# Moving block maxima, V additions and two low-part splits inside the queues of a fused attention, MLP and routed-expert kernel

## The chip, the cores and the metric

The kernel runs on one core of a Trainium2 chip. A time is the device time of one execution in microseconds. Engines: TensorE (PE), VectorE (DVE), ScalarE (ACT), GpSimd (POOL) and the sync engine (SP), which here issues nearly all DMAs. Each engine runs its own queue of instructions strictly in order and waits at semaphores.

## The reference

Three parts follow one another. Attention over 2 batches, 8 heads, 768 positions, 64 per head: each query sees the keys less than 16 positions away, and 24 block keys (the maximum of each 32 keys) with the block mean of V as their values:

```python
k_sum = k.reshape(B, H, nb, block, D).max(axis=3)
v_sum = v.reshape(B, H, nb, block, D).mean(axis=3)
scores_l = scale * np.matmul(q, k.transpose(0, 1, 3, 2))
scores_s = scale * np.einsum('bhsd,bhnd->bhsn', q, k_sum) + np.log(block)
a = softmax(concat([where(|i-j| < 16, scores_l, -1e9), scores_s]))
attn = np.matmul(a, np.concatenate([v, v_sum], axis=2))
```

Then a GELU-like MLP, 1536 tokens, 512 to 2048 to 512, `h * sigmoid(1.702 h)`, and a layer of 8 experts (512 to 1024 to 512, ReLU) of which each token takes one, chosen by a gate.

## The kernel before

**Groups.** Attention is cut into 24 groups of 64 queries (12 per batch). Groups 0 to 11 (the first batch) run in a loop of 12 rounds (`for i in range(FAST)`), each engine with its own order. Groups 12 to 23 run beside the MLP, whose 48 steps (3 chunks of 512 tokens, 16 hidden blocks of 128) are the second loop, `step(n)`. In step n TensorE does the hidden block n, then attention work `beside(n)`, then the output projection of block n-1, then `behind(n)`.

**Operands in two parts.** fp32 products are formed from high and low parts, so x, wi, wo and the hidden g are each split: ScalarE casts the high part (`context_high`, L629; wi L634; wo L638; g L689) and VectorE subtracts it for the low part (`context_low`, L873; wi L912; wo L917; g L967). A product is three matmuls of 128x512 (L1246).

**A group's path.** GpSimd copies the window of keys and the block keys (`keys_of`, L487 and L489); TensorE multiplies (scores, L1304); VectorE scales and masks (`score`, L883) and takes the maximum (L891); ScalarE takes the exponent of half of it with the maximum as bias (L616), GpSimd subtracts the maximum from the other half (L495) and ScalarE does its exponent (L619); VectorE sums, adds a guard and inverts (L897, L902, L908); GpSimd multiplies (`normalise`, L502); TensorE turns the weights (L1313), ScalarE copies them out (L624), and TensorE multiplies with the V window (context, L1324). In round i stand scores i, turn i-3, context i-4; the queries are turned on TensorE (L1240) for two groups at a time and copied by ScalarE (L608).

**Block means.** The means of V are matmuls (L1280) into PSUM. ScalarE copies them to `vsum` in round 2 (L659), SP then writes them into all four V windows (`load_sums`, L347) before it issues the next queries, windows and weights. The first context waits for that (`sums_in`). For the second batch GpSimd first adds the two V rows of a partition in place (`add_rows`, L509, three times, in steps 1, 2 and 3), and three matmuls (L1285) behind step 6 use them.

**Late keys.** The keys of the second batch (`LATE_KEYS = {0: 3, 1: 4, 2: 5}`: step to third) are turned by TensorE in halves, copied by ScalarE (L603) and VectorE (L855), and VectorE takes their block maxima right behind each half (L865), two of them for each third. The first half of the first third stands ahead of step 0. GpSimd copies keys of group 12 in step 3, TensorE takes its scores in step 4. In VectorE's step the order is: low wi of n+1, statistics of a group, gf (L965) and g_lo, score, low part of a context, maximum, late keys, low wo of n+1.

**The end of the rounds.** In round 11 VectorE does the score of group 11, low part of group 6, maximum, low part of group 7. The first hidden block on TensorE waits for low part 7 (`xlo_ok`).

Of the kernel before, what the change touches and what calls it, by code (L numbers as in the profile page):

```python
# [15 lines left out]
def attention_gelu_ffn_routed_experts(nc, q, k, v, w_in, w_out, w_gate, w1, w2, out):  # L16
# [18 lines left out]
    ST = S // P  # L35
# [14 lines left out]
    FAST = GB  # L50
    DEEP = 2 * TPC
# [19 lines left out]
    with ctx:  # L71
# [152 lines left out]
        def after(eng, what, n):  # L224

            if not isinstance(n, int) or n > 0:
                eng.wait_ge(what, n)
# [48 lines left out]
        LATE_KEYS = {0: 3, 1: 4, 2: 5}  # L276
# [5 lines left out]
        def by_act_keys(first):  # L282
            return 3 * ST // 2 if first else 3 * ST // 2 + 2 * ST

        def by_dve_keys(first):
            return ST // 2 if first else ST // 2 + 2 * ST
# [146 lines left out]
        def _(pool):  # L433
# [71 lines left out]
            def add_rows(n):  # L505

                buf = n - ST // 2
                pool.wait_ge(v_in[buf], 32)
                pool.tensor_tensor(vst[:, buf, :, 0:D], vst[:, buf, :, 0:D], vst[:, buf, :, D:2 * D],  # L509
                                   ALU.add).then_inc(va_ok, 1)  # L510
# [10 lines left out]
            for n in range(2 * NF):  # L521
                if score_group(n - 1) is not None:
                    subtract_max(score_group(n - 1))
                if query_group(n) is not None:
                    keys_of(query_group(n))
                if score_group(n - 1) is not None:
                    normalise(score_group(n - 1))
                if n in (1, 2, 3):
                    add_rows(ST // 2 + n - 1)

# [52 lines left out]
        def _(act):  # L585
# [19 lines left out]
            def query(p, bank):  # L605
                act.wait_ge(tq_ps, p + 1)
                after(act, s_ps, 2 * p - 2)
                act.copy(qT[:, p % 2, :, :], ps[:, bank, :].rearrange("p (a s) -> p a s", s=P)).then_inc(qt_ok, 1)  # L608

            def exponent(g):  # L610
                u = g % 2
                by = by_act(g)
                act.wait_ge(mx_ok, g + 1)
                after(act, pn_ok, g - 1)
                for a in range(by):
                    act.activation(ex[:, u, a, :], sc[:, u, a, :], ACT.Exp, bias=mx[:, u, a:a + 1],  # L616
                                   accum_out=sm[:, u, a:a + 1])
                act.wait_ge(sub_ok, g + 1)
                act.activation(ex[:, u, by:, :], sc[:, u, by:, :], ACT.Exp).then_inc(ex_ok, 1)  # L619
# [24 lines left out]
            for i in range(FAST):  # L644
                if i == FAST - 3:
                    split_in(0)
                if i == FAST - 2:
                    split_out(0)
                if i >= 5:
                    context_high(i - 5, 5 + (i - 5) % 2)  # L650
                if i == FAST - 1:
                    context_high(DEEP - 1, 6)
                if i >= 3:
                    turned_weights(i - 3, 3 + (i - 3) % 2)
                if i % 2 == 0 and 2 <= i < FAST - 2:
                    query(i // 2 + 1, 0)
                if i == 2:
                    act.wait_ge(vs_ps, ST)
                    act.copy(vsum[LOC:KEYS, :], ps[0:NSUM, 7, :]).then_inc(vs_sb, 1)  # L659
                exponent(i)  # L660
                if i == 0:
                    query(1, 0)
# [170 lines left out]
        def _(dve):  # L833
# [14 lines left out]
            def late_keys(n, half):  # L848
                at = ST // 2 + 2 * (n - ST // 2) + half
                pairs = range(2 * half, 2 * half + 2)  # L850
                dve.wait_ge(kt_ps, at + 1)
                dve.wait_ge(kc_ok, 2 * FAST)
                for e in range(2):
                    dst, src = turned_keys(n, 1, e, late_bank(at), pairs)
                    dve.tensor_copy(dst, src).then_inc(ktv_sb, 1)  # L855
                late = 2 * (at + 1 - ST // 2)
                block_max(n, pairs, by_act_keys(True) + late, by_dve_keys(True) + late)

            def block_max(n, pairs, by_act, by_dve):
                b, i = divmod(n, ST // 2)  # L860
                dve.wait_ge(kt_sb, by_act)
                dve.wait_ge(ktv_sb, by_dve)
                at = PAD + n * STRETCH
                per = STRETCH // BLK
                dve.tensor_reduce(ksum[:, b, pairs.start:pairs.stop, per * i:per * i + per],  # L865
                                  kT[:, pairs.start:pairs.stop, at:at + STRETCH].rearrange("p a (n s) -> p a n s", s=BLK),
                                  AX, ALU.max).then_inc(ks_done, 1)
# [8 lines left out]
            def score(g, bank, at):  # L876
                u, t = g % 2, g % GB
                kind = (t > 0) + (t == GB - 1)
                dve.wait_ge(s_ps, g + 1)
                if g == 0:  # L880
                    dve.wait_ge(cst, 1)
                after(dve, ex_ok, g - 1)
                dve.scalar_tensor_tensor(  # L883
                    sc[:, u, :, :].rearrange("p (e a) k -> p e (a k)", e=2), ps[:, bank:bank + 2, at:at + 2 * KEYS], SCALE,
                    mask[:, kind:kind + 1, :].broadcast_to([P, 2, 2 * KEYS]), ALU.mult, ALU.add
                ).then_inc(s_sb, 1)
# [37 lines left out]
            key_max(1)  # L924
            key_max(2)
            for i in range(FAST):
                score(i, 1, 0)
                if i == FAST - 1:
                    context_low(i - 5, 5 + (i - 5) % 2)
                    maximum(i)  # L930
                    context_low(DEEP - 1, 6)
                if i >= 1:
                    total(i - 1)
                if i < FAST - 1:
                    maximum(i)
                if i >= 1:
                    guarded(i - 1)
                if 5 <= i < FAST - 1:
                    context_low(i - 5, 5 + (i - 5) % 2)
                if i >= 1:  # L940
                    inverse(i - 1)
                if i == FAST - 3:
                    split_in(0)
                if i == FAST - 2:
                    split_out(0)
# [4 lines left out]
            def step(n):  # L950
                u, (c, f) = n % 2, divmod(n, NF)
                if n < STEPS:
                    if n + 1 < STEPS:
                        split_in(n + 1)
                    if score_group(n - 1) is not None:
                        total(score_group(n - 1))
                        guarded(score_group(n - 1))
                        inverse(score_group(n - 1))
                    if n == LOGIT_SLOT + 3:
                        dve.wait_ge(lg_ps, 1)  # L960
                        dve.tensor_copy(logits[:, 0:TPC, :], ps[:, 6, 0:TPC * E].rearrange("p (i e) -> p i e", e=E)
                                        ).then_inc(lg_sb, 1)
                    dve.wait_ge(sig_ok, n + 1)
                    after(dve, gh_ok, n - 1)
                    dve.tensor_tensor(gf[:, u, :], ps[:, u, :], sig[:, u, :], ALU.mult).then_inc(gf_ok, 1)  # L965
                    dve.wait_ge(gh_ok, n + 1)
                    dve.tensor_tensor(g_lo[:, u, :], gf[:, u, :], g_hi[:, u, :].bitcast(F32),  # L967
                                      ALU.subtract).then_inc(gl_ok, 1)
                if score_group(n) is not None:
                    score(score_group(n), 6, CH // 2)  # L970
                if context_group(n) is not None:
                    context_low(context_group(n), 7)
                if score_group(n) is not None:
                    maximum(score_group(n))
                if n in LATE_KEYS:
                    if n > 0:
                        late_keys(LATE_KEYS[n], 0)
                    late_keys(LATE_KEYS[n], 1)
                if f == 0 and c >= 1:
                    dve.wait_ge(o_done, c * NF)  # L980
                    if c >= 2:
                        dve.wait_ge(x2_st, 16 * TPC * (c - 1))
                        dve.wait_ge(gt_ps, TPC * (c - 1))
                    for a in range(2, 4):
                        dve.tensor_copy(x2[:, a, :], ps[:, 2 + a, :]).then_inc(x2v_ok, 1)
                if n + 1 < STEPS:
                    split_out(n + 1)
                if c == NC_ - 1:
                    prepare(f)
# [671 lines left out]
```

## Time and profile before

| | |
|---|---|
| time, median of 3 runs | 571.1 us (568.21 to 571.71) |
| the profiled execution | 569.81 us, span 568.1 us |
| granted TensorE clock, mean | 0.994 |
| busy: PE, DVE, ACT, POOL | 536.6, 323.7, 291.6, 129.8 us |

Read it from the top: TensorE is busy for 94% of the span, so the others matter where TensorE waits for them. The clock is near full, with one stretch of half clock early on. All times in the rows below are microseconds from the start of the span.

### The profile page before, as it was taken

Reading aid. Unit: us, or ns where it says so; the run is one execution under the profiler, and the core shown is the slowest. Engines: PE = TensorE matmul, PEld = TensorE weight load, DVE = VectorE, ACT = ScalarE, POOL = GpSimd, SP = SyncE. Lnnn points to the kernel's source line nnn. Section 1 sums busy time; section 2 is a strip of 40 time slices with the busy share of each in tenths; the row PEclk is TensorE's granted clock in tenths of the full one; section 3 lists DMA queues with packets and bytes.
Section 4 is the critical chain, followed back from the end, with each engine's and each line's share of the span. In section 5 each row is a group of like instructions: output and inputs, shape, how many; then the busy total and the mean of one; then the engine's idle time right before and its main releaser. Section 6 shows DMA issues by size and latency. Waiting matters only on the chain.

```text
span 568.1 us, 10015 instructions
## 1 busy us (share of the span) xinstructions
PE 536.6 (94%) x3192; PEld 425.2 (75%) x3193; DVE 323.7 (57%) x533; ACT 291.6 (51%) x482; POOL 129.8 (23%) x194
## 2 busy tenths in 40 slices
PE   5698899999999999999999999989999999999994
PEld 4366686888877778878878888667788888888873
DVE  4678866576666666655456666685544221147621
ACT  4588556677777666644534555415444222246420
POOL 5674232132322222100000000013322121124211
PEclk9989999999999999999999999999999999999998
DMA  9979962533434332223424910219826211117300
GB/s 236 155 175 253 259 143 71 140 92 103 108 121 130 89 87 76 74 87 100 148 80 184 308 59 1 75 33 346 326 64 270 78 37 55 37 39 254 120 19 24
DMA packets 88747, 71.79 MB, mean 126 GB/s; under 512 B 34439, under 2 KB 71303, under 8 KB 88712
## 3 DMA queue, kind: packets, MB, share of 16 engines
q1 hardware_dynamic: 85112, 63.21, 38.8%
q0 software_dynamic: 2560, 7.61, 3.9%
q10 hardware_dynamic: 1040, 0.52, 0.3%
q8 instruction: 20, 0.33, 0.3%
q14 instruction: 15, 0.12, 0.1%
HBM read 64.63 MB, written 7.08 MB: 126 GB/s over the span
## 4 chain that ended last, share of the span: by engine, by line
PE 79%; DVE 6%; DMA 4%; SPq 3%; issue 3%; ACT 3%; ACTq 0%; POOL 0%; DVEq 0%; POOLq 0%
PE ps L1246 42%; PE ps L1563 9%; PE ps L1534 8%; PE ps L1240 5%; PE ps L1568 4%; PE ps L1541 4%; DMA over_xlo<-in_moe_w_dram 2%; PE ps L1324 2%; PE ps L1304 2%; PE ps L1313 1%; SPq L320 1%; DMA qst<-in_q_dram 1%; DVE gf L965 1%; SPq L307 1%; DVE sc L883 1%
## 5 line engine op out<-in xcount | busy, mean ns | idle before, releaser
L1246 PE MATMUL ps<-wo_hi,g_hi 128*128 128x512 f32 x192 | 78.4, 408 | 0.0
L1246 PE MATMUL ps<-xhi,wi_hi 128*128 128x512 f32 x192 | 76.4, 398 | 1.1 <-DVE xlo L873 1.1
L1246 PE MATMUL ps<-wo_hi,g_lo 128*128 128x512 f32 x192 | 75.2, 392 | 0.0
L1246 PE MATMUL ps<-xhi,wi_lo 128*128 128x512 f32 x192 | 75.0, 391 | 0.0
L1246 PE MATMUL ps<-wo_lo,g_hi 128*128 128x512 f32 x192 | 74.8, 390 | 0.0
L1246 PE MATMUL ps<-xlo,wi_hi 128*128 128x512 f32 x192 | 74.8, 389 | 0.0
L1534 PE MATMUL ps<-w1s,xs_hi 128*128 (+1 forms) x240 | 61.5, 397 | 2.0 <-issue 1.9
L917 DVE TENSOR_TENSOR wo_lo<-wo,wo_hi 128x512 fp32r<-128x512 f32 x48 | 42.9, 894 | 22.2 <-ACT wo_hi L638 20.9
L965 DVE TENSOR_TENSOR gf<-ps,sig 128x512 f32<-128x512 f32 x48 | 33.2, 691 | 35.5 <-ACT sig L681 35.4
L967 DVE TENSOR_TENSOR g_lo<-gf,g_hi 128x512 fp32r<-128x512 f32 x48 | 34.1, 711 | 32.9 <-ACT g_hi L689 32.9
L1534 PEld LDWEIGHTS ps<-w1s,xs_hi 128*128 128x128 f32 x240 | 43.8, 188 | 11.7 <-issue 3.3
L1563 PE MATMUL ps<-w_hi,hT_hi 128*128 (+1 forms) x120 | 48.9, 407 | 1.3 <-ACT hT_hi L766 1.3
L681 ACT ACTIVATE sig<-ps 128x512 f32<-128x512 f32 x48 | 28.7, 598 | 39.0 <-PE ps L1246 38.9
L766 ACT CAST hT_hi<-ps 128x1024 fp32r<-128x1024 f32 x14 | 14.2, 1014 | 66.0 <-PE ps L1240 66.0
L1563 PE MATMUL ps<-w_lo,hT_hi 128*128 (+1 forms) x120 | 47.5, 396 | 0.0
L689 ACT CAST g_hi<-gf 128x512 fp32r<-128x512 f32 x48 | 29.8, 621 | 33.8 <-DVE gf L965 33.8
L495 POOL TENSOR_TENSOR sc<-sc,mx 128x240 f32<-128x240 f32 (+1 forms) x24 | 18.9, 786 | 110.2 <-DVE mx L891 108.8
L1246 PEld LDWEIGHTS ps<-xhi,wi_hi 128*128 128x128 f32 x192 | 36.0, 188 | 10.2 <-issue 3.0
L1246 PEld LDWEIGHTS ps<-wo_hi,g_hi 128*128 128x128 f32 x192 | 36.0, 188 | 9.2 <-issue 2.7
L1246 PEld LDWEIGHTS ps<-wo_hi,g_lo 128*128 128x128 f32 x192 | 36.0, 188 | 8.1
L1246 PEld LDWEIGHTS ps<-xhi,wi_lo 128*128 128x128 f32 x192 | 36.0, 188 | 7.8
L1246 PEld LDWEIGHTS ps<-xlo,wi_hi 128*128 128x128 f32 x192 | 36.1, 188 | 7.1
(215 smaller groups left out, 967.6 us busy)
## 6 DMA issues: line engine op xcount, KB each, us to landing
wi<-in_moe_w_in_dram SPq DMA_DIRECT2D x48, 256.0 KB, 3.5
wo<-in_moe_w_out_dram SPq DMA_DIRECT2D x48, 256.0 KB, 2.8
over_xhi<-in_moe_w_dram SPq DMA_DIRECT2D x10, 1024.0 KB, 6.4
over_xlo<-in_moe_w_dram SPq DMA_DIRECT2D x20, 512.0 KB, 6.4
vwin<-in_v_dram SPq DMA_DIRECT2D x20, 192.0 KB, 4.0
qst<-in_q_dram SPq DMA_DIRECT2D x12, 256.0 KB, 5.4
vst<-in_v_dram SPq DMA_DIRECT2D x6, 512.0 KB, 7.4
x_rows<-x SPq DMA_DIRECT2D x12, 256.0 KB, 3.3
```

Of the source, the lines that this page charges most:

```text
L495: pool.tensor_tensor(sc[:, u, by:, :], sc[:, u, by:, :], bcast(mx[:, u, by:], 2, [P, PAIRS - by, KEYS]), ALU.add).then_inc(sub_ok, 1)
L681: act.activation(sig[:, u, :], ps[:, u, :], ACT.Sigmoid, scale=1.702).then_inc(sig_ok, 1)
L689: act.copy(g_hi[:, u, :], gf[:, u, :]).then_inc(gh_ok, 1)
L917: dve.tensor_tensor(wo_lo[:, n % 2, :], wo[:, n % AHEAD, :], wo_hi[:, n % 2, :].bitcast(F32), ALU.subtract).then_inc(wol_ok, 1)
L965: dve.tensor_tensor(gf[:, u, :], ps[:, u, :], sig[:, u, :], ALU.mult).then_inc(gf_ok, 1)
L967: dve.tensor_tensor(g_lo[:, u, :], gf[:, u, :], g_hi[:, u, :].bitcast(F32), ALU.subtract).then_inc(gl_ok, 1)
L1240: last = pe.transpose(ps[:, bank + a // 4, (a % 4) * P:(a % 4 + 1) * P], src(a), ident[:, :])
L1246: last = pe.matmul(dst, lhs[x], rhs[y], start=start and i == 0, stop=stop and i == 2)
L1534: pe.matmul(ps[:, 2 + n, :], xs_hi[:, a, :], w1s[:, slot, i, a, at], start=a == 0 and i == 0, stop=False)
L1541: last = pe.matmul(ps[:, 2 + n, :], xs_lo[:, a, :], w1s[:, slot, 0, a, at], start=False, stop=a == KD - 1)
L1563: pe.matmul(ps[:, 0, :], hT_hi[:, a, :], w[:, slot, a, :], start=a == 0 and i == 0, stop=False)
L1568: last = pe.matmul(ps[:, 0, :], hT_lo[:, a, :], w2_hi[:, slot, a, :], start=False, stop=a == KF - 1)
```

## The change

Four moves; no instruction is added or removed.

1. ScalarE, round 2: the copy of the block means comes ahead of the copy of the turned queries.
2. VectorE, round 11: low parts of groups 6 and 7 come ahead of the score of group 11.
3. VectorE, late keys: the two block maxima of a third are taken one step later (`late_max`), behind that later step's own late keys and ahead of its low wo.
4. GpSimd: all three `add_rows` come in step 3, behind the keys of group 12.

```diff
-                if n in (1, 2, 3):
-                    add_rows(ST // 2 + n - 1)
+                if n == 3:
+                    for i in range(ST // 2):
+                        add_rows(ST // 2 + i)
...
-                if i % 2 == 0 and 2 <= i < FAST - 2:
-                    query(i // 2 + 1, 0)
                 if i == 2:
                     act.wait_ge(vs_ps, ST)
                     act.copy(vsum[LOC:KEYS, :], ps[0:NSUM, 7, :]).then_inc(vs_sb, 1)
+                if i % 2 == 0 and 2 <= i < FAST - 2:
+                    query(i // 2 + 1, 0)
...
                     dve.tensor_copy(dst, src).then_inc(ktv_sb, 1)
-                late = 2 * (at + 1 - ST // 2)
-                block_max(n, pairs, by_act_keys(True) + late, by_dve_keys(True) + late)
+
+            def late_max(n):
+                for half in range(2):
+                    late = 2 * (2 * (n - ST // 2) + half + 1)
+                    block_max(n, range(2 * half, 2 * half + 2), by_act_keys(True) + late, by_dve_keys(True) + late)
...
+                if i == FAST - 1:
+                    context_low(i - 5, 5 + (i - 5) % 2)
+                    context_low(DEEP - 1, 6)
                 score(i, 1, 0)
                 if i == FAST - 1:
-                    context_low(i - 5, 5 + (i - 5) % 2)
                     maximum(i)
-                    context_low(DEEP - 1, 6)
...
+                if n - 1 in LATE_KEYS:
+                    late_max(LATE_KEYS[n - 1])
```

## Rows read from the trace of the kernel before

**Rows 1.** Windows: stretch, its length, busy us of each engine, clock, DMA share.
```profile
44.00:48.50 4.50, 2.28 (x40) 1.84 (x41) 3.93 (x11) 3.33 (x13) 3.13 (x6) 1.00 1.24 207
62.76:75.41 12.65, 10.87 (x69) 8.97 (x69) 10.45 (x19) 6.24 (x13) 2.87 (x3) 1.00 1.06 245
75.41:355.00 279.59, 278.52 (x1629) 221.92 (x1628) 174.80 (x283) 168.03 (x265) 42.62 (x47) 1.00 0.36 108
```

**Rows 2.** The chain that ended last, 0 to 150 us: start, us, what.
```profile
23.85 3.92 DMA vwin<-vsum
...
51.41 0.69 DVE ksum L865
```

**Rows 3.** TensorE's timeline in rounds 0 to 6: start, us, line, in brackets idle before.
```profile
18.38 1.90 PE L1280 MATMUL ps<-vst,blk_mean 128*24 128x512 f32 x4
...
25.38 0.65 PE L1313 MATMUL ps<-ident,pn 128*120 128x128 f32 x4
27.91 0.75 PE L1324 MATMUL ps<-pt,vwin 120*64 120x64 f32 x16 [1.88 <-DMA vwin<-vsum]
...
29.63 1.08 PE L1304 MATMUL ps<-kcat,qT 64*64 64x120 f32 x16
...
32.34 0.64 PE L1304 MATMUL ps<-kcat,qT 64*64 64x120 f32 x16
```

**Rows 4.** ScalarE's timeline, rounds 1 and 2.
```profile
20.76 0.39 ACT L619 ACTIVATE ex<-sc 128x240 f32<-128x240 f32 x1
...
23.25 0.57 ACT L659 COPY vsum<-ps 24x512 f32<-24x512 f32 x1
```

**Rows 5.** Windows again, the microsecond before the transfer of the means.
```profile
22.00:23.00 1.00, 1.00 (x20) 0.78 (x20) 0.70 (x3) 0.36 (x1) 0.70 (x3) 1.00 0.07 13
```

**Rows 6.** GpSimd's timeline, round 3, first and last of its four operations.
```profile
26.09 0.58 POOL L495 TENSOR_TENSOR sc<-sc,mx 128x240 f32<-128x240 f32 x1 [1.38 <-PE ps L1313]
...
28.00 0.27 POOL L489 COPY kcat<-ksum 128x96 f32<-128x96 f32 x1
```

**Rows 7.** VectorE's timeline, round 11.
```profile
46.48 0.66 DVE L883 SCALAR_TENSOR_TENSOR sc<-ps,mask 128x480 f32<-128x480 f32 x1 [0.57 <-PE ps L1304]
...
47.94 0.41 DVE L873 TENSOR_TENSOR xlo<-ps,xhi 128x256 fp32r<-128x256 f32 x1
```

**Rows 8.** VectorE's timeline, MLP steps 0 to 4.
```profile
55.16 0.89 DVE L855 COPY kT<-ps 64x256 f32<-64x256 f32 x2
...
56.75 1.15 DVE L917 TENSOR_TENSOR wo_lo<-wo,wo_hi 128x512 fp32r<-128x512 f32 x1
...
59.91 1.58 DVE L967 TENSOR_TENSOR g_lo<-gf,g_hi 128x512 fp32r<-128x512 f32 x1 [0.69 <-ACT g_hi L689]
...
63.12 0.88 DVE L855 COPY kT<-ps 64x256 f32<-64x256 f32 x2
...
67.39 0.69 DVE L967 TENSOR_TENSOR g_lo<-gf,g_hi 128x512 fp32r<-128x512 f32 x1 [0.69 <-ACT g_hi L689]
68.00 0.42 DVE L873 TENSOR_TENSOR xlo<-ps,xhi 128x256 fp32r<-128x256 f32 x1
...
82.03 0.42 DVE L873 TENSOR_TENSOR xlo<-ps,xhi 128x256 fp32r<-128x256 f32 x1 [0.44 <-ACT xhi L629]
```

**Rows 9.** GpSimd's timeline, MLP steps 1 and 2.
```profile
56.37 0.99 POOL L502 TENSOR_TENSOR pn<-ex,rs 128x480 f32<-128x480 f32 x1 [6.22 <-PE ps L1313]
59.65 1.29 POOL L509 TENSOR_TENSOR vst<-vst 128x512 f32<-128x512 f32 x1 [2.29 <-DMA vst<-in_v_dram]
```

**Rows 10.** TensorE's timeline, MLP steps 0 to 5.
```profile
48.50 0.47 PE L1246 MATMUL ps<-xhi,wi_hi 128*128 128x512 f32 x1 [1.07 <-DVE xlo L873]
...
64.20 0.69 PE L1324 MATMUL ps<-pt,vwin 120*64 120x64 f32 x16 [1.44 <-issue]
...
68.56 0.63 PE L1240 MATMUL ps<-ident,kst 128*128 128x128 f32 x4 [0.35 <-DVE xlo L873]
...
85.00 0.60 PE L1313 MATMUL ps<-ident,pn 128*120 128x128 f32 x4
```

## Prediction

> **What bounds the kernel now.** I read the stages first: from 75.41 us to 355.00 us TensorE is busy 278.52 of 279.59 us, while from 62.76 to 75.41 it is busy 10.87 of 12.65, and from 44.00 to 48.50 only 2.28 of 4.50 [rows 1]. So the kernel is bound by TensorE once the MLP runs, and what can be gained lies ahead of 75.4 us. The chain that ended last says who holds TensorE there: early the transfer of the block means into the V windows (3.92 us from 23.85), later VectorE's queue, a block maximum of 0.69 us at 51.41 among it [rows 2]. TensorE's own timeline shows the same as gaps: 1.88 us ahead of 27.91 for that transfer [rows 3], then 1.07 us ahead of 48.50, 1.44 ahead of 64.20 and 0.35 ahead of 68.56 [rows 10]. The reader should see that these gaps are all there is to win, some 4.7 us, and that behind them TensorE is full, which hands on every microsecond won but gives no more.
>
> **Part 1, block means ahead of the third query copy.** In round 2 ScalarE now copies the query, for which it waits on TensorE, and only then the means, at 23.25 [rows 4]. The means are there when the last mean matmuls end, 18.38 + 1.90 = 20.28 [rows 3], and ScalarE's exponent of group 1 ends at 20.76 + 0.39 = 21.15 [rows 4]. So the copy can start at about 21.1 instead of 23.25, 2.15 us earlier. SP waits for just this copy, with the loads of queries 4 and 5 and the later windows behind it; all of these go out earlier too. The transfer would be issued at about 21.7. From 22 to 23 us the DMA engines' share is 0.07 [rows 5], so what was queued has drained by the time the descriptors are out, and I keep 3.92 us to landing [rows 2]: 25.6 us. TensorE, in order, ends the turn of group 1's weights at 25.38 + 0.65 = 26.03 [rows 3], so the first context starts at 26.0 instead of 27.91: 1.9 us. The bounds of this are 0 (the transfer lands no earlier) and 1.9 (TensorE's order).
>
> What then carries it on is not TensorE. The exponent of group 2 no longer has the 0.57 us copy between it and the query copy, so the exponent, the sum, the next maximum and GpSimd's subtraction of group 3 come about 0.7 us earlier, at 25.3 instead of 26.09. From there GpSimd's queue is the limit: its subtraction, product and two key copies run from 26.09 to 28.00 + 0.27, back to back, so a group costs 2.2 us [rows 6]. Its keys of group 5 are ready at 27.5 and of group 6 at 29.7; the scores of group 5 start at 27.6 (29.63 before) and of group 6 at 29.8 (32.34 before) [rows 3]: 2.0 and 2.5 us won. That second number counts on TensorE at full clock. Before, the same scores took 1.08 us at 29.63 and 0.64 at 32.34 [rows 3], the lower of its two levels and the upper one, after an engine mostly idle from 26.03 to 27.91. With that gap gone I expect no fall; if it falls all the same, about 0.5 us of the 2.5 goes. Behind group 6 the same queues run as before, so the lead stays. **Part 1: 2.5 us, bounds 0 and 2.5.**
>
> **Part 2, low parts of groups 6 and 7 ahead of the last scores.** Before: scores 46.48, low part 6, maximum, low part 7 at 47.94; TensorE's first hidden block waits for the last, to 48.50 [rows 7, 10]. Now both low parts (0.33 us each, back to back) fill the time in which VectorE waited 0.57 us for the last score matmuls [rows 7]. ScalarE's high parts they wait for end at about 46.1 and 46.4, so the scores start at about 46.8, the maximum at 47.4 as before, and nothing behind it on VectorE, ScalarE or GpSimd gets later. The hidden block starts 1.07 us earlier. Not all of this lasts: the next hidden block needs the low weights that VectorE splits later on.
>
> **Part 3, block maxima a step later.** Six reductions of 0.69 us (0.60 back to back) leave the places ahead of the splits. The walk on the old time axis: the first one at 51.41 [rows 2] goes, so the second hidden block starts at 52.1 instead of 52.75; 0.6 us won. The key copies of step 0 then end at 55.8 instead of 56.05 (55.16 + 0.89) [rows 8]; the splitting of wo follows at once, with no reduction between. Before it took 1.15 us from 56.75, beside GpSimd's product of 56.37 to 57.36 [rows 8, 9]. Now the product starts at 55.8 too and ends at 56.8, and I let the split end as far behind it as before (57.90 - 57.36 = 0.54): 57.3. So 0.6 us is won there, not 0.9. Low wi and gf follow at 57.2 and 57.9, g_lo at 59.3. **Part 4, the V rows behind group 12's keys**, bears here: the old g_lo took 1.58 us from 59.91, beside the V addition of 59.65 to 60.94, and the next one in the same queue 0.69 (the one ahead of 68.00) [rows 8, 9]. With the addition gone it ends at 60.0 instead of 61.49. Two pairs of key copies with 0.89 us each follow; they are out at 61.8 instead of 64.00 (63.12 + 0.88) [rows 8]. The context that waited for them to 64.20 now finds them done, since TensorE ends the hidden block at 62.5: 1.7 us won there. Next come two maxima (1.2), splits, gf and g_lo, so low part 9 ends at 66.8 instead of 68.42, and the late keys that waited for it start at 66.95 instead of 68.56 [rows 8, 10]: **1.6 us is what parts 2 to 4 leave.** Of the 2.86 us of gaps, about 1.25 stays, in three smaller waits.
>
> Bounds: if GpSimd's product comes after the split rather than ahead of it, the split takes 0.69 and the sum is 1.9; if g_lo doesn't shorten, 0.7.
>
> By the Trainium skill (SBUF — State Buffer, "SBUF: two separate sides") the port pair of VectorE and GpSimd is an exclusive lock, which a VectorE operation with two SBUF inputs needs against a GpSimd operation that reads SBUF, and the second waits for the whole of the first. Here g_lo ends 0.55 us behind the addition and the split 0.54 behind the product [rows 8, 9]; by that rule, the trace agrees, and the same rule speaks against this change, as the additions now come three in a row: a result of that is rival (b).
>
> **What the moves cost.** GpSimd's key copies of group 12 now wait for maxima in step 3, behind g_lo of step 3. On the old axis less 1.6 us, that g_lo ends at about 73.4, two maxima at 74.6, the copy of maxima at 75.0. TensorE wants them for group 12's scores in step 4, which it reaches at about 77: covered by about 2 us. If that cover is gone, TensorE waits by what is missing. The three additions follow, 75 to 79 on the old axis; the matmuls that read them come behind step 6, at about 93, covered by 14 us. Beside them run VectorE's splits and g_lo of step 4. Each can be held by one addition, so 3 x 1.29 = 3.9 us at most [rows 9], against low part 10, out at 82.03 + 0.42 = 82.45 and wanted by the turn at 85.00 [rows 8, 10]: slack 2.55, cost 0 to 1.3 us. I take 0, since VectorE has idle time there. Weight loads follow SP's queue, which moves with part 1 and not with the rest: no wait of ScalarE on them is shown, and I take 0.
>
> **Sum.** 2.5 + 1.6 = 4.1 us. The profiled execution took 569.81 us (span 568.1 and 1.7 around it), 1.3 us below the median of 571.1; off the one this gives 565.7, off the other 567.0. I predict between them, 566.4. A difference of 1% (5.7 us) is about the least that a measurement of this kernel tells from no change, so the likeliest verdict is no change.
>
> **Rivals.** (a) The early half gives nothing: the means land no earlier because the queries ahead of them in the rings still hold the engines, or GpSimd's ring takes it back. For it: the ring's 2.2 us a group, near the 2.4 us from one group to the next that I walk with. Against it: the share of 0.07 [rows 5]. Then 1.6 us remain, 568.9. Chance 0.16. (b) The additions in a row hold VectorE into low part 10, place and price as above, 1.3 us: 567.7. It would need all three to hit; chance 0.10. (c) The gaps close further than walked, because copies and splits no longer meet GpSimd at all and the clock gives back its 1.3 us (three pieces of four matmuls or sixteen small ones at 1.08 instead of 0.64 [rows 3]) in full: 5.5 to 6 us, 564.7. Chance 0.14. (d) The other side: the granted clock falls later than before. Its fall cost little in the attention rounds, which wait for GpSimd; from 44.00 to 48.50 TensorE is sparse as well, and a fall that begins there runs into the hidden blocks, where half clock costs half of its length. It is slower than before from 2 x 4.1 = 8.2 us of length; at 12 us it costs 6 and gives 572.3. Against it: no fall there before, and the gap becomes smaller. Chance 0.04. (e) The edits do nothing because TensorE and ScalarE reach the same points by other waits: 570.5, chance 0.06. The forecast has 0.50.
>
> **How the numbers follow.** The range takes in (a), (b) and (c) with their spread, 563.6 to 569.8, and leaves out (d), (e) and some of the tails. Faster by over 1% needs (c) or the forecast with luck of the measurement: 0.20. Slower by over 1%: 0.03. Within: 0.77.
>
> **What would show it.** In the changed profile: means copied near 21.1 and the first context near 26.0; no TensorE at half clock between 28 and 32; scores of group 6 near 29.8. Then, less 2.5 us: no wait ahead of the first hidden block, g_lo of step 1 at 0.69 us, no wait ahead of context 9, additions after the keys of group 12, and one TensorE wait of about 0.4 us ahead of the last late keys. The prediction is wrong if the first context starts after 27, if the scores of group 12 wait for their keys, or if a new gap stands between step 4 and step 8.

## The result and the profile after

The changed kernel takes 565.84 us (median of 8 executions, 565.38 to 567.25), the kernel before 570.26 in the same series (568.21 to 572.09): ratio 0.9924, 95% interval 0.9905 to 0.9943, or 3.3 to 5.4 us: a gain clear of zero, and under the 2% from which a kernel is called faster here. The profiled executions are 3.65 us apart (566.16 and 569.81 us; spans 564.4 and 568.1). Forecast were 566.4 us, 4.1 us of gain and the verdict of no change. The lines of the program moved down, so scores are L1311, contexts L1331, late keys and queries L1247, splits L916 and L921 in this profile.

TensorE after, windows as in [rows 1], shifted by the lead that each stage has:

```profile
41.50:45.00 3.50, 2.28 (x41) 2.05 (x42) 3.23 (x9) 2.78 (x10) 2.80 (x5) 1.00 1.22 228
58.80:71.51 12.71, 12.32 (x76) 9.83 (x74) 11.06 (x21) 7.09 (x15) 0.51 (x1) 1.00 1.16 249
71.51:351.00 279.49, 278.03 (x1627) 221.58 (x1626) 176.13 (x285) 167.49 (x264) 47.38 (x51) 1.00 0.37 109
```

The stage that was busy for 10.87 of 12.65 us is full for 12.32 of 12.71; the long one behind it is as full as before, so the lead stays. The rounds, TensorE and ScalarE, answering to [rows 3, 4]:

```profile
25.43 0.65 PE L1320 MATMUL ps<-ident,pn 128*120 128x128 f32 x4
26.01 0.69 PE L1331 MATMUL ps<-pt,vwin 120*64 120x64 f32 x16
26.63 0.66 PE L1247 MATMUL ps<-ident,qst 128*128 128x128 f32 x4
27.68 0.64 PE L1311 MATMUL ps<-kcat,qT 64*64 64x120 f32 x16 [0.40 <-issue]
...
29.87 0.64 PE L1311 MATMUL ps<-kcat,qT 64*64 64x120 f32 x16 [0.35 <-issue]
```

```profile
21.22 0.57 ACT L658 COPY vsum<-ps 24x512 f32<-24x512 f32 x1
22.68 0.58 ACT L609 COPY qT<-ps 128x512 f32<-128x512 f32 x1 [0.89 <-PE ps L1247]
```

The means are copied at 21.22 (23.25), the first context stands right behind the turn, at 26.01 (27.91), and the gap of 1.88 us is gone. Group 6's scores start at 29.87 (32.34). GpSimd, as in [rows 6]:

```profile
25.39 0.59 POOL L495 TENSOR_TENSOR sc<-sc,mx 128x240 f32<-128x240 f32 x1 [0.64 <-DVE mx L895]
...
27.31 0.27 POOL L489 COPY kcat<-ksum 128x96 f32<-128x96 f32 x1
27.59 0.58 POOL L495 TENSOR_TENSOR sc<-sc,mx 128x240 f32<-128x240 f32 x1
```

VectorE at the end of the rounds and in steps 1 to 4, as in [rows 7, 8], and GpSimd beside it, as in [rows 9]:

```profile
43.74 0.76 DVE L877 TENSOR_TENSOR xlo<-ps,xhi 128x256 fp32r<-128x256 f32 x2 [0.27 <-ACT xhi L630]
44.42 0.65 DVE L887 SCALAR_TENSOR_TENSOR sc<-ps,mask 128x480 f32<-128x480 f32 x1
...
53.57 1.44 DVE L921 TENSOR_TENSOR wo_lo<-wo,wo_hi 128x512 fp32r<-128x512 f32 x1
...
57.02 0.69 DVE L972 TENSOR_TENSOR g_lo<-gf,g_hi 128x512 fp32r<-128x512 f32 x1 [0.69 <-ACT g_hi L690]
57.75 1.81 DVE L856 COPY kT<-ps 64x256 f32<-64x256 f32 x4
...
76.43 1.26 DVE L972 TENSOR_TENSOR g_lo<-gf,g_hi 128x512 fp32r<-128x512 f32 x1 [0.69 <-ACT g_hi L690]
...
78.70 0.43 DVE L877 TENSOR_TENSOR xlo<-ps,xhi 128x256 fp32r<-128x256 f32 x1 [0.44 <-ACT xhi L630]
```

```profile
53.47 0.99 POOL L502 TENSOR_TENSOR pn<-ex,rs 128x480 f32<-128x480 f32 x1 [5.75 <-PE ps L1320]
...
72.44 4.71 POOL L509 TENSOR_TENSOR vst<-vst 128x512 f32<-128x512 f32 x3
79.76 1.36 POOL L495 TENSOR_TENSOR sc<-sc,mx 128x480 f32<-128x480 f32 x1 [2.62 <-DVE mx L895]
```

And the gaps of TensorE in the steps, as in [rows 10]:

```profile
49.66 0.50 PE L1253 MATMUL ps<-xhi,wi_hi 128*128 128x512 f32 x1 [0.70 <-DVE wi_lo L916]
...
53.68 0.63 PE L1247 MATMUL ps<-ident,kst 128*128 128x128 f32 x4 [0.35 <-DVE kT L856]
...
60.22 0.69 PE L1331 MATMUL ps<-pt,vwin 120*64 120x64 f32 x16
...
64.65 0.63 PE L1247 MATMUL ps<-ident,kst 128*128 128x128 f32 x4 [0.39 <-DVE xlo L877]
...
91.80 2.75 PE L1292 MATMUL ps<-vst,blk_mean 128*24 128x512 f32 x6 [0.46 <-DVE xlo L877]
```

The gaps of 1.07, 1.44 and 0.35 us became 0.70, 0.35 and 0.39: 1.42 us less. And there is a new one ahead of the mean matmuls, 0.46 us. The lead on the old trace is 3.98 us at the context (60.22 for 64.20), 3.91 at the last late keys (64.65 for 68.56), and 3.52 at the mean matmuls (91.80; before they stood at 95.32). The chain that ended last shows where 0.4 us went, behind the three additions:

```profile
72.48 4.67 POOL vst L509 x3
...
79.77 1.37 POOL sc L495
...
83.14 1.28 ACT L682
...
85.06 0.70 DVE gf L970
...
91.32 0.43 DVE xlo L877
```

The last addition holds g_lo of step 4 for 0.57 us; group 12's score and maximum come later by that, the subtraction on GpSimd is held by a split that now starts first (1.36 us where a free one takes 0.99), and behind it wait ScalarE's exponent, its table load, the sigmoid and gf of step 5. VectorE catches up part of it by step 6. Why the last addition lies so late is in the queue itself: it starts behind the keys of group 12, and these wait for the two maxima that part 3 put at 70.88:

```profile
70.88 1.27 DVE L869 TENSOR_REDUCE ksum<-kT 128x16 f32<-128x512 f32 x2
```

### The profile page after: what moved, and what is told of

It is laid out like the page before. It is cut to its first block, busy times and chain, and to the rows that moved or that the text cites. A ratio compares the mean times of both kernels' runs of the same rounds, so it can differ in the third digit from the quotient of the medians.

```text
span 564.4 us, 10015 instructions
## 1 busy us (share of the span) xinstructions
PE 534.7 (95%) x3192; PEld 423.7 (75%) x3193; DVE 323.9 (57%) x533; ACT 291.1 (52%) x482; POOL 129.6 (23%) x194
## 4 chain that ended last, share of the span: by engine, by line
PE 76%; DVE 8%; ACT 5%; issue 4%; DMA 3%; POOL 2%; SPq 1%; ACTq 0%; DVEq 0%; POOLq 0%
PE ps L1253 38%; PE ps L1570 9%; PE ps L1541 8%; PE ps L1247 5%; PE ps L1575 4%; PE ps L1548 4%; DMA over_xlo<-in_moe_w_dram 2%; PE ps L1311 2%; PE ps L1331 2%; PE ps L1320 1%; DVE gf L970 1%; DVE sc L887 1%; ACT g_hi L690 1%; ACT kT L596 1%; DMA kst<-in_k_dram 1%
## 5 line engine op out<-in xcount | busy, mean ns | idle before, releaser
L921 DVE TENSOR_TENSOR wo_lo<-wo,wo_hi 128x512 fp32r<-128x512 f32 x48 | 41.6, 866 | 21.0 <-ACT wo_hi L639 20.0
L970 DVE TENSOR_TENSOR gf<-ps,sig 128x512 f32<-128x512 f32 x48 | 33.2, 691 | 34.5 <-ACT sig L682 34.4
L690 ACT CAST g_hi<-gf 128x512 fp32r<-128x512 f32 x48 | 29.8, 621 | 31.8 <-DVE gf L970 31.8
```

What stands on the lines that cost most here:

```text
L690: act.copy(g_hi[:, u, :], gf[:, u, :]).then_inc(gh_ok, 1)
L921: dve.tensor_tensor(wo_lo[:, n % 2, :], wo[:, n % AHEAD, :], wo_hi[:, n % 2, :].bitcast(F32), ALU.subtract).then_inc(wol_ok, 1)
```

## The experiments

Each was timed beside the kernel before, in three series (the change in one of its own, with 570.26 for before). For the late stage I read two distances in the profile, which don't contain the rounds: from the start of group 7's context (45.15 before) to the last late keys, and to the mean matmuls behind step 6.

| kernel | median, us | ratio to before (95%) | to late keys | to mean matmuls |
|---|---|---|---|---|
| before | 570.02, 570.50, 569.35 | | 23.41 | 50.17 |
| the change | 565.84 | 0.9924 (0.9905 to 0.9943) | 21.93 | 49.08 |
| means_only (1) | 567.35 | 0.9968 (0.9948 to 0.9989) | 23.47 | 50.22 |
| all_but_means (2, 3, 4) | 569.63 | 0.9989 (0.9970 to 1.0008) | 21.93 | 49.08 |
| low_parts_only (2) | 570.00 | 0.9999 (0.9982 to 1.0017) | 23.26 | 50.02 |
| maxima_only (3) | 569.08 | 0.9978 (0.9962 to 0.9995) | 21.80 | 48.56 |
| adds_only (4) | 570.00 | 0.9994 (0.9977 to 1.0011) | 22.95 | 49.71 |
| all_but_adds (1, 2, 3) | 566.84 | 0.9934 (0.9913 to 0.9956) | 22.50 | 49.27 |
| all_but_low_parts (1, 3, 4) | 566.89 | 0.9958 (0.9936 to 0.9980) | 21.80 | 48.95 |
| means_and_maxima (1, 3) | 568.51 | 0.9967 (0.9946 to 0.9987) | 21.81 | 48.57 |
| adds_beside_copies | 565.71 | 0.9933 (0.9909 to 0.9958) | 22.07 | 48.84 |
| means_maxima_beside | 566.40 | 0.9951 (0.9932 to 0.9969) | 21.82 | 48.57 |
| filler | 570.94 | 1.0022 (1.0000 to 1.0043) | 23.74 | 50.50 |
| filler_short | 569.57 | 0.9998 (0.9977 to 1.0019) | 22.91 | 49.68 |

The intervals reach 1 us and more to either side, so the parts have to be read from the distances. How far these can be trusted the table shows too. Four of its kernels have the late stage of the kernel before (before, means_only and the two fillers), and the distance to the late keys is 23.41, 23.47, 23.74 and 22.91 us in them. One cause is the landing of the V rows. The first addition starts 14.50 us behind group 7's context in before and 14.00 in filler_short, so that it holds g_lo of step 1 for less, 1.05 us for 1.58:

```profile
58.86 1.29 POOL L509 TENSOR_TENSOR vst<-vst 128x512 f32<-128x512 f32 x1 [1.77 <-DMA vst<-in_v_dram]
59.65 1.05 DVE L967 TENSOR_TENSOR g_lo<-gf,g_hi 128x512 fp32r<-128x512 f32 x1 [0.69 <-ACT g_hi L689]
```

Another may be half clock, which fell on the first hidden blocks in filler and adds_only (below). Kernels in which no addition meets g_lo of step 1 agree far better: the change and all_but_means to 0.01 us, the four without part 2 (maxima_only, means_and_maxima, all_but_low_parts, means_maxima_beside) to 0.02. So 0.5 us against before is no evidence by itself, while 0.1 us between two kernels without that meeting is.

**The halves.** means_only is the first move of the diff alone (the copy of the means above `query`), all_but_means the other three.

> Part 1 alone on the kernel before: the block means are copied ahead of the query in round 2. Theory A (the two halves of the change add up, and this one is worth the 2.4 us by which the last scores of the rounds moved): ratio 0.9957, span 2.4 us shorter, group 6's scores near 29.9, no TensorE at half clock between 28 and 32, and the gaps of the MLP's first steps unchanged (1.07, 1.44 and 0.35 us). Theory B (the late gaps would have taken it back, so it pays only together with the other parts): under 1 us, ratio above 0.998.

> Parts 2, 3 and 4 without part 1. Theory A: 3.90 us of lead at the hidden block of step 4 less the 2.43 of part 1 less 0.4 that the additions cost at step 6 leaves 1.1 us, ratio 0.998; context of group 9 about 1.5 us earlier than 64.20, and the half clock at 28 to 32 us as before. Theory B (the halves need each other): about 0.

means_only wins 1.8 us (0.6 to 3.0 by its interval), and its late stage is the old one, 23.47 and 50.22 us long: nothing is taken back. all_but_means has the late stage of the whole change to the hundredth, 21.93 and 49.08, which is 1.09 us less than before; its ratio, 0.6 us, is not clear of zero. By the distances the halves don't need each other, theory A. By the medians they give 1.8 + 0.6 = 2.4 us against the 4.3 us of the whole, a difference that the intervals just allow; the clock, below, has a share in it. The profiled execution of all_but_means lay at half clock for 10 us of the rounds, though (below), so "as before" was wrong.

**Parts 2, 3 and 4 alone.** Their edits are those of the diff, one at a time.

> Part 2 alone on the kernel before: low parts of groups 6 and 7 ahead of the last scores. Theory A: the first hidden block starts 1.07 us earlier, but the second one waits for its low weights behind a block maximum as before, so at most 0.1 us of it is left at step 2: time the same within 0.2 us. Theory B (a microsecond of TensorE won stays won): 1.07 us faster, ratio 0.998.

> Part 3 alone: block maxima one step later. Theory A (VectorE's queue is the path from the second hidden block to step 2, and each maximum taken out of it moves the next split by 0.6 us): the second hidden block is held by the end of the first, which starts at 48.50 as before, so nothing is won at step 0; the context of group 9 comes about 0.7 us earlier; 0.6 to 0.9 us faster. Theory B (the late maxima make group 12's keys late): TensorE waits ahead of the scores of group 12.

> Part 4 alone: additions behind the keys of group 12. Theory A: g_lo of step 1 takes 0.69 us instead of 1.58, so the context of group 9 starts 0.9 us earlier; of that 0.3 to 0.5 is lost at steps 4 to 6 where the additions now lie: 0.4 to 0.6 us faster. Theory B (g_lo is not held by the addition): g_lo stays at 1.58 and the time stays.

> The change without part 4: additions in steps 1 to 3 as before. Theory A: 0.9 us of the late lead is gone since g_lo of step 1 is held again, 0.4 us is back since no addition lies beside step 4: 0.3 to 0.5 us slower than the whole change, ratio to before 0.9932. Theory B (a V row lands too early or late to meet g_lo once the queue is ahead): the same as the whole change or faster by 0.4.

Part 2 alone is worth nothing by the time: the second hidden block then waits 1.36 us for its low weights. The 0.15 us of the distances are no gain of it either: 0.13 of them is a shorter meeting, g_lo of step 1 at 1.45 us for 1.58. Part 4 alone has distances 0.46 us shorter. Its g_lo is down to 0.69 us, but the granted clock was at the lower level from 46.3 to 49.7 us, on the first hidden block, so what it is worth at full clock is not measured. Part 3 alone is worth 1.61 us by both distances, twice what was expected, and more than the three together (1.48, and 1.09 at the mean matmuls). Its VectorE and GpSimd rows say why:

```profile
59.98 0.69 DVE L970 TENSOR_TENSOR g_lo<-gf,g_hi 128x512 fp32r<-128x512 f32 x1 [0.69 <-ACT g_hi L689]
```

```profile
60.62 1.30 POOL L509 TENSOR_TENSOR vst<-vst 128x512 f32<-128x512 f32 x1 [2.60 <-DMA vst<-in_v_dram]
```

The addition starts when its V rows land, and that doesn't come earlier when VectorE's queue gets shorter. With two maxima out of its way g_lo of step 1 is over (60.67) about when the addition starts, and the meeting that part 4 removes doesn't happen. It is missed by little: by 0.14 us in means_and_maxima, where g_lo ends at 59.62 and the addition starts at 59.76. In all_but_adds it does happen, from 56.85 to 58.13 beside an addition from 56.29, and 22.50 us is the price of the meeting, 0.57 over 21.93. There the addition starts 13.74 us behind group 7's context, in maxima_only 14.82 and in means_and_maxima 15.01. Part 1 is not the reason, since means_and_maxima has it too (and means_only stands at 14.55, before at 14.50). all_but_adds differs from means_and_maxima by part 2 alone; whether that moves the landing, or landings scatter that far, these runs leave open.

**Where the additions meet nothing.** Both kernels make GpSimd wait for g_lo:

```diff
+                if n in (1, 2):
+                    pool.wait_ge(gl_ok, n + 1)
+                    for i in ((0, 1), (2,))[n - 1]:
+                        add_rows(ST // 2 + i)
```

once in the whole change in place of its own additions, once with parts 1 and 3 alone. The other two leave out part 2, or parts 2 and 4.

> The changed kernel with the additions of V rows put beside VectorE's key copies and block maxima: GpSimd waits for g_lo of step 1 and does two, waits for g_lo of step 2 and does the third. Theory A (the additions in a row at step 3 hold VectorE's g_lo and splits of step 4, and that is the 0.4 us lost between steps 4 and 6): no VectorE operation lengthened at steps 3 and 4, the wait of 0.46 us ahead of the mean matmuls gone, 0.4 us faster than the changed kernel, ratio to before 0.9917. Theory B (the loss at step 6 comes from the statistics of group 12 and not from the additions): the same time as the changed kernel and the wait stays.

> Parts 1 and 3 only. Theory A (part 3 alone carries all of the late gain, since with the maxima gone g_lo of step 1 is over before the V addition, which waits for its transfer; the other two parts take from it): from the context of group 7 to the last late keys 21.8 us as with part 3 alone, to the mean matmuls 48.6 (the whole change 49.08), so 0.4 to 0.5 us faster than the whole change, ratio to before 0.9917. Theory B (with part 1 the V rows land so that an addition meets g_lo again): g_lo of step 1 above 1 us, last late keys at 22.5 or later, as fast as the whole change at best.

> Parts 1 and 3, and the additions held by GpSimd until g_lo of steps 1 and 2 are done, so that they lie beside key copies and maxima. Theory A (these are the places where an addition meets nothing): last late keys 21.8 us behind the context of group 7, mean matmuls 48.6 or less, as fast as parts 1 and 3 or up to 0.3 us faster. Theory B (an addition pushed to 60 us now meets the split of wo of step 2): that split above 1 us and last late keys at 22.1.

> The change without part 2. Theory A (part 2 gives TensorE nothing it keeps and makes VectorE's queue 0.15 us later): last late keys 21.8 us behind the context of group 7 instead of 21.93, mean matmuls at 48.9 instead of 49.08, time as the whole change or 0.1 to 0.2 us faster. Theory B (part 2 is worth what it wins at the first hidden block): 0.3 us or more slower than the whole change.

In adds_beside_copies the additions lie beside key copies and maxima, and g_lo of step 4 is free:

```profile
58.50 1.30 POOL L509 TENSOR_TENSOR vst<-vst 128x512 f32<-128x512 f32 x1 [3.78 <-DMA vst<-in_v_dram]
60.03 1.28 POOL L509 TENSOR_TENSOR vst<-vst 128x512 f32<-128x512 f32 x1 [0.23 <-DMA vst<-in_v_dram]
64.65 1.28 POOL L509 TENSOR_TENSOR vst<-vst 128x512 f32<-128x512 f32 x1 [3.33 <-DVE g_lo L973]
```

```profile
76.83 0.69 DVE L973 TENSOR_TENSOR g_lo<-gf,g_hi 128x512 fp32r<-128x512 f32 x1 [0.69 <-ACT g_hi L691]
```

The new wait of 0.46 us is gone. The second addition now meets the split of step 2, so late keys come 0.14 us later, and 0.24 us of the 0.4 remain as gain (48.84 for 49.08). Between all_but_low_parts and means_and_maxima only part 4 differs, and there the additions in a row cost 48.95 - 48.57 = 0.38 us. Part 2 costs 21.93 - 21.80 = 0.13 us, beside parts 3 and 4: the maximum of group 11 starts at 45.10, 2.38 us behind group 7's context, and before it was 2.23. means_maxima_beside has the 21.82 and 48.57 us that its theory A named, with no split of step 2 held (0.70 us), and doesn't rest on where the V rows land.

The distance between the two points, last late keys to mean matmuls, says what the additions in a row need to cost anything. It is 26.75 to 26.77 us in every kernel without them, 27.15 in the change, all_but_means and all_but_low_parts, but 26.76 in adds_only, which has them too. There the maxima are not late, the additions start at 71.53 and hold g_lo of step 3 and one split, and g_lo of step 4 is free. So the cost is one of part 4 together with part 3.

By the distances parts 1 and 3 are the best set. By the time no kernel here is shown to beat the change. adds_beside_copies, at 0.9933, can't be told from it. means_and_maxima, expected 0.9917, came out at 0.9967, a miss: the change's 0.9924 lies outside its interval, and means_maxima_beside, with the same distances in the same series, is 2.1 us faster by the median. The two distances don't hold what was lost there; the clock, next, holds part of it.

**The clock.** Both kernels put matmuls of 240 columns, into a free bank and used by nothing, ahead of the first context of the kernel before; eight of them, then five:

```diff
+                if i == 4:
+                    pe.wait_ge(vs_sb, 1)
+                    for j in range(5):
+                        pe.matmul(ps[:, 7, 0:2 * KEYS], ident[:, :], mask[:, j % 2, :], start=True, stop=True)
```

> The kernel before with eight idle matmuls of 240 columns into a free bank while TensorE waits for the block means (they compute nothing that is used; the output is the same). Theory A (TensorE's idle stretch ahead of the first context is what is followed by half clock, and the clock is on the path there): all of 28 to 32 us at full clock, group 6's scores near 31.0 instead of 32.34, 1.3 us faster, ratio 0.9977. Theory B (the clock falls there all the same): the pieces at 1.1 us stay and the time too. Theory C (full clock, but GpSimd's ring hides it): the pieces at 0.65, the time within 0.4 us of before.

> The kernel before with five idle matmuls (2.0 us at 0.4 each as measured) instead of eight, so that the first context is not held by them. Nothing of them is used. Theory A (keeping TensorE busy ahead of the first context spares the half clock, and the clock is on the path): full clock from 28 to 32 us, group 6's scores near 31.0, mean clock of the executions near 0.994 instead of 0.990, ratio 0.9977. Theory B (GpSimd's ring hides the clock): full clock, scores of group 6 not before 31.8, ratio above 0.999.

Eight took 3.3 us and held the first context back to 29.32, so that run says little of the time. Five ended in time:

```profile
25.95 2.19 PE L1348 MATMUL ps<-mask,ident 128*128 128x240 f32 x10
28.16 0.69 PE L1324 MATMUL ps<-pt,vwin 120*64 120x64 f32 x16
...
29.36 0.64 PE L1304 MATMUL ps<-kcat,qT 64*64 64x120 f32 x16
...
31.12 0.64 PE L1304 MATMUL ps<-kcat,qT 64*64 64x120 f32 x16
```

Full clock, group 6's scores at 31.12, 1.22 us earlier than in [rows 3], as theory A had it. But group 7's context starts at 44.86, only 0.29 us ahead of before, and the ratio is 0.9998: theory B in its outcome. Group 7's scores follow group 5's by 5.1 us through two rounds of the queues in both, 29.63 to 34.74 and 29.36 to 34.46, so TensorE's hurry with group 6 alone is lost. Part 1 moves group 5's scores as well, and so keeps its lead.

Nor is the fall bound to the gap ahead of the first context. low_parts_only has that gap, 1.86 us, and ran through it and the rounds at full clock:

```profile
27.79 0.69 PE L1325 MATMUL ps<-pt,vwin 120*64 120x64 f32 x16 [1.86 <-DMA vwin<-vsum]
28.41 0.66 PE L1241 MATMUL ps<-ident,qst 128*128 128x128 f32 x4
28.99 0.64 PE L1305 MATMUL ps<-kcat,qT 64*64 64x120 f32 x16
```

In means_and_maxima, which has no such gap, the profiled execution ran at the lower level already at the scores of group 4:

```profile
25.04 1.08 PE L1309 MATMUL ps<-kcat,qT 64*64 64x120 f32 x16 [0.83 <-POOL kcat L489]
26.05 1.11 PE L1318 MATMUL ps<-ident,pn 128*120 128x128 f32 x4
27.09 1.12 PE L1329 MATMUL ps<-pt,vwin 120*64 120x64 f32 x16
```

and its group 7 context starts at 44.75, where the change has 42.72. A second fall stands far behind, from 379.6 to 383.0 us, in a stretch where TensorE waits again (busy for 2.2 of the 4 us from 376). The windows 360 to 400 us of this kernel and of means_maxima_beside, with the clock third from the end:

```profile
360.00:400.00 40.00, 36.01 (x201) 26.87 (x194) 26.78 (x76) 16.52 (x20) 8.09 (x7) 0.96 0.52 188
360.00:400.00 40.00, 36.51 (x208) 27.99 (x203) 28.38 (x76) 16.17 (x19) 9.88 (x8) 1.00 0.56 203
```

Four profiles have this late fall (low_parts_only, adds_only, all_but_adds, means_and_maxima), and from the mean matmuls to the end of the span they take 473.5 to 473.7 us, the other ten 471.7 to 473.2. So with its two falls the profiled execution of means_and_maxima is 2 to 3 us behind what its distances promise. The executions timed say much the same: at a mean clock of 0.993 or more the medians of the two kernels are 567.76 (six of 12) and 566.34 (nine of 10), at 0.995 or more 566.39 (two) and 565.88 (seven). So most of the miss goes with the clock, as far as two executions can tell, and what part 3 without part 4 costs in time stays open.

Over the executions of the three series and of the change, the mean granted clock is below 0.993 in 59 of 87 of the kernel before and in 32 of 48 of the four without part 1 (the fillers apart), in 17 of 62 of the seven with it, and in 9 of 24 of the two fillers. Such a mean counts falls wherever they lie. The 59 have a median 1.1 us above the other 28 (570.41 and 569.28). Among executions at 0.993 or more, means_only has a median of 567.29 (seven), all_but_means 568.15 (three) and the change 565.68 (seven of its eight): 2.0, 1.1 and 3.6 us under 569.28. So at like clock the halves nearly add up, and of the 4.4 us between the medians of the change and of before some 0.8 are rarer falls. In three of the profiles without part 1 and without a fall in the rounds (low_parts_only, adds_only, filler_short) group 7's context starts at 44.50 to 44.86, and in five with part 1 and no fall at 42.55 to 43.00; the sixth, with a later landing of the means (first context at 26.86), at 43.56. So part 1 is worth 1.9 us at equal clock (means 44.70 and 42.82; 1.75 with the sixth), and the rest of the 2.43 us between the two profiles is the half clock of the one before. That a low mean clock becomes rarer with part 1 is shown by the counts. Why, is only argued: TensorE idles less from 24 to 28 us. The fillers, which do nothing but keep it busy there, point the same way with their 9 of 24.

## Why the prediction was right, and where it missed

**The bound** was right: all that was won was won ahead of 75 us, and the full TensorE behind handed it on. The list of gaps was not: "these gaps are all there is to win, some 4.7 us" leaves out 1.32 us ahead of 45.15, which stands in the change as well (1.36 ahead of 42.72), and part 1 gave more than the 1.88 us of its own gap.

```profile
45.15 0.69 PE L1324 MATMUL ps<-pt,vwin 120*64 120x64 f32 x16 [1.32 <-DVE xlo L873]
```

**Part 1**, 2.5 us, came at 2.43 to the last scores of the rounds (43.34 for 45.77), with every stop of the walk within 0.15 us: 21.1 and 21.22, 26.0 and 26.01, 27.6 and 27.68, 29.8 and 29.87. What was wrong is the price tag of its pieces: "about 0.5 us" was given to the clock, which is near what the runs show (2.43 against 1.9), but "with that gap gone I expect no fall" isn't so in every execution. Falls became rarer, they didn't end. That raises the gain of the medians, 4.4 us, over the 3.65 us of the two profiles, and the forecast had no term for it.

**Part 2** was right in that the maximum doesn't gain and the next block takes most back, and missed by a tenth: the maximum came 0.15 us later against the rest, since two low parts and a score in a row end there. Its first hidden block stands 2.04 us behind group 7's context for 3.35 before, so 1.3 us earlier for the 1.07 forecast, and nothing of it is left at the late keys.

**Parts 2 to 4 together**, 1.6 us, measured 1.48 at the last late keys. The stops again: second hidden block 3.09 us ahead (3.1 forecast), context 9 3.98 (4.2), late keys 3.91 (4.1). The 1.48 stand against a profile of before whose meeting was a long one (1.58 us); against the late stage of filler_short the same keys come 0.98 us earlier. The split of wo beside the product took 1.44 us, as the walk let it: it ends at 55.01, 0.55 us behind the product's 54.46, and g_lo of step 4 at 77.69, 0.54 behind the additions' 77.15. By the Trainium skill (SBUF — State Buffer, "SBUF: two separate sides") the port pair that VectorE and GpSimd share is locked for a whole instruction; the trace agrees again. What was mis-assigned is who earns it: I had the addition's move carry 0.9 us and the maxima the rest, while the maxima alone carry 1.61 and make the move needless, in two profiles where the addition missed g_lo by at most 0.14 us.

**The cover of the moved additions** is the step that failed: "I take 0, since VectorE has idle time there". The prediction calls itself wrong "if a new gap stands between step 4 and step 8", and one does, 0.46 us at the end of step 6. The additions cost 0.38 us, inside the bounds of 0 and 1.3, but by another path than rival (b). Low part 10 was in time (79.13 for the turn at 81.10). The delay went through group 12's subtraction, exponent and the two table loads into gf of step 5, and came out at step 6. Idle time on VectorE at step 4 was no cover, since what it hides behind is ScalarE's queue, where that delay meets the table loads. And it is part 3 that brings the last addition to g_lo of step 4: in adds_only, with the maxima at their old place, the cover of 0 held.

**The keys of group 12** had 2 us of cover, as said: copied at 72.48, wanted at 74.93. **Rival (a)** is excluded by the first context, (c) by the gaps left. (d) was not seen to decide, though its mechanism was: falls at 47.3 to 50.7 us stand in the profile of filler and at 46.3 to 49.7 in that of adds_only. Two misses work against each other in the sum: the additions' 0.4 us were left out, and so were the 0.8 us that rarer falls give to the median. That they nearly cancel is luck; the part that the prediction reasoned out, 4.1 us, is 3.5 us at the mean matmuls and 3.6 at like clock.

## What to carry to other kernels

Price an operation that waits for a DMA by when its data lands, not by where it stands in the queue: shortening the neighbour's queue can end a collision that one would otherwise pay to remove. Look then at how narrowly it is missed: an explicit wait, as in means_maxima_beside, keeps the two apart whatever the landing. Before reading tenths from a stretch of the profile, compare that stretch in kernels that leave it alone. Walk each chain through every second round; an engine's hurry in one round is lost where the loop runs over two. And when something is moved into an engine's idle time, follow the one operation that it delays through all engines, table loads included, before calling it covered.

## What the runs showed of the hardware

The granted clock fell in different places in kernels that differ little: from 24.2 to 34.5 us in all_but_means, at 28.4 to 31.8 before, near 48 in filler and adds_only, near 380 in four profiles, and nowhere in the rounds in low_parts_only. TensorE had idled shortly before each fall, but so it had in low_parts_only, 1.86 us ahead of its first context, and nothing fell. A VectorE operation of 128x512 with two SBUF inputs that meets a GpSimd operation ends 0.54 or 0.55 us behind it, in the four meetings worked out here ([rows 8, 9] and above), while key copies out of PSUM (1.80 us for four beside an addition) took the time they take alone (1.81).
